# A gated convolution's contraction: four token tiles together instead of three, with copies and turns in another order

**Profiler page.** How to read it: one execution, slowest core, us unless ns; L and a number is a source line. 1 busy time by engine, 2 the same in 40 slices (tenths; PEclk the granted TensorE clock), 3 DMA queues, 4 the chain that set the end, 5 groups by cost and what they waited for, 6 DMA issues and landing times.

```text
span 1031.9 us, 15402 instructions
## 1 busy us (share of the span) xinstructions
PE 985.3 (95%) x6360; PEld 884.9 (86%) x6360; DVE 459.4 (45%) x707; ACT 295.2 (29%) x535; POOL 143.6 (14%) x124
## 2 busy tenths in 40 slices
PE   5699987999999999999999999999999999999998
PEld 4587876889999999999999999999898897997996
DVE  5676766555232232222322322224378196293490
ACT  2245545543111111111111111114244244153341
POOL 4542533000000000000000000000014033042041
PEclk9799998999999999999999999999999999999999
DMA  8969566442200200102002011052020200201001
GB/s 287 383 241 348 183 242 245 161 166 62 92 1 1 93 1 32 62 1 91 0 0 91 0 34 59 1 153 83 21 92 1 92 31 31 91 0 41 21 1 62
DMA packets 41400, 92.72 MB, mean 90 GB/s; under 512 B 6912, under 2 KB 7040, under 8 KB 41088
## 3 DMA queue, kind: packets, MB, share of 16 engines
q1 hardware_dynamic: 37312, 82.08, 22.8%
q10 hardware_dynamic: 3456, 6.29, 1.6%
q0 software_dynamic: 576, 3.55, 0.9%
HBM read 66.74 MB, written 25.17 MB: 89 GB/s over the span
## 4 chain that ended last, share of the span: by engine, by line
PE 65%; issue 19%; POOL 6%; DMA 5%; DVE 2%; SPq 1%; ACT 1%; POOLq 0%; ACTq 0%; DVEq 0%
PE ps L829 26%; PE ps L844 26%; POOL g_lo L1260 6%; PE ps L562 5%; DMA k_win<-in_k 4%; PE ps L1204 2%; PE ps L526 2%; PE ps L553 2%; PE ps L536 1%; PE ps L818 1%; DMA mix_in<-mix_scratch 1%; SPq L280 0%; DMA y_scratch<-u_sb 0%; DVE k_win L229 0%; PE ps L619 0%
## 5 line engine op out<-in xcount | busy, mean ns | idle before, releaser
L829 PE MATMUL ps<-un_hi,w 128*128 128x384 f32 x1024 | 285.8, 339 | 1.6 <-ACT mix_sb L403 1.6
L844 PE MATMUL ps<-w,h_hi 128*128 128x512 f32 x768 | 241.1, 395 | 0.0
L805 DVE SCALAR_TENSOR_TENSOR h_lo<-ps,h_hi 128x384 fp32r<-128x384 f32 x128 | 71.2, 556 | 280.0 <-ACT h_hi L744 280.0
L829 PEld LDWEIGHTS ps<-un_hi,w 128*128 128x128 f32 x1024 | 187.2, 188 | 6.2 <-ACT mix_sb L403 1.8
L829 PE MATMUL ps<-un_lo,w 128*128 128x384 f32 x512 | 171.8, 336 | 0.0
L744 ACT ACTIVATE h_hi<-ps 128x384 fp32r<-128x384 f32 x128 | 62.9, 492 | 375.6 <-PE ps L829 375.6
L844 PEld LDWEIGHTS ps<-w,h_hi 128*128 128x128 f32 x768 | 144.0, 188 | 27.5
L844 PE MATMUL ps<-w,h_lo 128*128 128x512 f32 x384 | 149.4, 389 | 0.9 <-DVE h_lo L805 0.9
L1194 PE MATMUL ps<-y_hi,v 128*128 128x384 f32 x512 | 130.7, 334 | 0.8 <-issue 0.8
L1204 PE MATMUL ps<-v,g_hi 128*128 128x512 f32 x384 | 118.7, 390 | 0.0
L1159 DVE SCALAR_TENSOR_TENSOR conv<-h_pad,taps,conv 128x768 f32<-128x768 f32 x64 | 100.5, 1571 | 2.3
(11 more groups left out here) (96 smaller groups left out, 1053.9 us busy)
## 6 DMA issues: line engine op xcount, KB each, us to landing
v_win<-in_v SPq DMA_DIRECT2D x48, 260.0 KB, 5.5
k_win<-in_k SPq DMA_DIRECT2D x48, 256.0 KB, 5.6
w_raw<-in_moe_w SPq DMA_DIRECT2D x16, 512.0 KB, 3.7
q_sb<-in_q SPq DMA_DIRECT2D x24, 256.0 KB, 4.8
mix_scratch<-mix_sb ACTq DMA_DIRECT2D x24, 256.0 KB, 6.6
u_sb<-x_scratch SPq DMA_DIRECT2D x8, 768.0 KB, 4.6
mix_in<-mix_scratch SPq DMA_DIRECT2D x8, 768.0 KB, 6.3
y_scratch<-u_sb SPq DMA_DIRECT2D x8, 768.0 KB, 3.6
```

Of the source, the lines that this page charges most:

```text
L805: nc.vector.scalar_tensor_tensor(out=h_lo[:, m % 2, :], in0=ps[:, BH + m % 2, 0:HALF], scalar=0.0, in1=h_hi[:, m % 2, :].bitcast(F32), op0 ...
L829: last = nc.tensor.matmul(ps[:, BH + m % 2, 0:HALF], w[:, cols], x[:, par, c, :], start=(k == 0), stop=(k == 3 * ND - 1))
L844: last = nc.tensor.matmul(ps[:, BACC[s], :], h[:, m % 2, cols], w, start=(m == 0 and j == 0), stop=(m == M1T - 1 and j == 2))
```

**Old kernel.**

| What | Value |
|---|---|
| median of 3 runs | 1035.6 us (1033.51 to 1036.22) |
| the profiled execution, its own time | 1034.05 us |
| its span | 1031.9 us |
| TensorE matmul busy | 985.3 us (95%) |
| VectorE, ScalarE, GpSimd busy | 459.4, 295.2, 143.6 us |
| granted TensorE clock, mean | 0.99 |
| first expansion matmul of the stage starts at | 748.8 us |
| the chain's last stretch of matmuls (L1204) | 20.71 us, 90 matmuls |
| copy of a token tile (L1134) | 0.60 us, 24 times |
| store of a token tile, issue to landing | 2.0 us (median), 3.8 us (longest) |
| third turn of the first batch: turn starts, low half is done | 798.09 us, 800.05 us |

**Computes.**

```python
def _moe2_ref(x, w_in, conv_w, w_out):          # x (4, 768, 512), d_ff 1024, 3 taps
    h = np.maximum(x @ w_in, 0.0)
    hp = np.concatenate([zeros, h, zeros], axis=1)            # one position at each end
    conv_out = np.zeros_like(h)
    for k in range(3):
        conv_out += conv_w[k][None, None, :] * hp[:, k:k + S, :]
    gate = 1.0 / (1.0 + np.exp(-conv_out))
    return (h * gate @ w_out).astype(np.float32)
```

**Patch.** Token tiles 0 to 3 are contracted together, in banks 0, 1, 4 and 2 (bank 2 belongs to the expansions), and tiles 4 and 5 alone, in banks 0 and 1. The fifth and sixth turns move into the middle of those two. ScalarE's copies and splits stand in a new order, and two waits are added on TensorE.

```diff
-    BH, BT, BACC = (2, 6), 5, (0, 1, 4)
+    BH, BT = (2, 6), 5
+    BACC, TOGETHER = (0, 1, 4, 2, 0, 1), 4
@@ ScalarE
-                for s in range(4):
-                    if not last:
+                for word in "upper0 upper1 upper2 keep0 keep1 upper3 keep2 keep3 upper4 keep4 upper5 keep5".split():
+                    step, s = word[:-1], int(word[-1])
+                    if step == "keep":
+                        keep_out(b, s)
+                    elif not last:
                         upper(b + 1, s)
-                for t in range(TILES):
-                    keep_out(b, t)
-                    if not last and t in (2, 3):
-                        upper(b + 1, t + 2)
@@ TensorE
+                if not first:
+                    pe.wait_ge(o_kept, b * TILES - 2)
                 for m in range(M2T):
                     expand(b, m)
                 if not first:
                     pe.wait_ge(o_kept, b * TILES)
+                pe.wait_ge(relu_done, b * M2T + M2T - 1)
                 for m in range(M2T):
                     pe.wait_ge(g_lo_ready, b * M2T + m + 1)
-                    for t in range(3):
+                    for t in range(TOGETHER):
                         done = contract(t, m)
                         if m == M2T - 1:
                             done.then_inc(o_done, 1)
                     if not last and m >= M2T - 4:
                         turn(b + 1, m - M2T + 4)
-                for t in range(3, TILES):
-                    pe.wait_ge(o_kept, b * TILES + t - 2)
+                for t in range(TOGETHER, TILES):
+                    pe.wait_ge(o_kept, b * TILES + t - TOGETHER + 1)
                     for m in range(M2T):
                         done = contract(t, m)
+                        if not last and m == 3:
+                            turn(b + 1, t)
                     done.then_inc(o_done, 1)
-                    if not last and t < TILES - 1:
-                        turn(b + 1, t + 1)
```

More of the change, by code:

```diff
@@ L1133, in keep_out @@
                 act.wait_ge(st_o[t % 3], 16 * (2 * b + t // 3))
-            nc.scalar.activation(o_sb[:, t % 3, :], ps[:, BACC[t % 3], :], ACT.Copy).then_inc(o_kept, 1)
+            nc.scalar.activation(o_sb[:, t % 3, :], ps[:, BACC[t], :], ACT.Copy).then_inc(o_kept, 1)
         return weights, upper, relu, gate, gated_upper, keep_out
@@ L1203, in contract @@
             for j, (g, w) in enumerate(((g_lo, wo_hi), (g_hi, wo_lo), (g_hi, wo_hi))):
-                last = nc.tensor.matmul(ps[:, BACC[t % 3], :], g[:, m, cols], w,
+                last = nc.tensor.matmul(ps[:, BACC[t], :], g[:, m, cols], w,
                                         start=(m == 0 and j == 0), stop=(m == M2T - 1 and j == 2))
```

**Forecast.** TensorE was taken to bound the last stage. Three removed waits, 4.3 + 2.1 + 0.8 = 7.2 us, less a little for small new gaps, gave 6.6 us gained: 1029.0 us predicted, range 1026.8 to 1032.0.

**After the run.** Change in run time: -0.58%.

| | before | after |
|---|---|---|
| median, 7 runs each | 1033.5 us (1030.4 to 1036.2) | 1028.3 us (1025.4 to 1029.4) |
| ratio, 95% interval | | 0.9942 (0.9926 to 0.9958) |
| the profiled execution, its own time | 1034.05 us | 1029.38 us |
| its span | 1031.9 us | 1027.3 us |
| TensorE matmul busy | 985.3 us | 984.5 us |

A forecast was written before the change was run, and what follows sets the result against it.

The forecast's parts named there:

- The copy that frees a bank: Before the fourth token tile, TensorE's wait for ScalarE's copy of bank 0 should vanish: 1.43 us three times, 4.3 us.
- The second turn: It comes 0.6 to 0.9 us late in three batches; a fourth tile per pass removes this, about 2.1 us.
- The wait in the last batch: TensorE awaits the last g_lo, 0.76 us; seven passes longer by 0.69 us each cover it, 0.8 us in the sum.
- Small new gaps: A little taken off the 7.2 us sum for new gaps, leaving 6.6 us gained.
- The last turn: It stands 2.7 us ahead of the next expansion; its split takes 2.0 us from the turn's start, 1 us to spare.
- the strongest way to no gain: Fourth tile's copy waits for its store, holding later splits; stalls over 2 us in three batches, ending at about 1036.5 us.

**Why the prediction was right, and what its account of the causes lacked.**

The forecast was a gain of 6.6 us and a time of 1029.0 us. Measured were a gain of 6.0 us (4.3 to 7.6) and 1028.3 us. The main cause of the gain is that TensorE, which sets the pace of the last stage, no longer waits inside it: the stage went from 280.02 to 272.90 us, 7.12 us, with the same matmuls. Most of that, 4.2 us, comes from ScalarE copying the finished token tile out ahead of the split of the fourth turn. The sum of the forecast, before a deduction, was 7.2 us.

- **The copy that frees a bank, 4.3 us expected.** The forecast said that TensorE waits because ScalarE splits the fourth turn first and copies the bank afterwards, 1.43 us in each of three batches. Right in size and place. With that one copy moved ahead in the kernel before, and three tiles still together, the stage took 275.79 us, 4.23 us less. With the copies put back behind in the changed kernel it took 277.20 us, 4.30 us more. The forecast also named the longer pass of four tiles, by which the bank is final 2.1 us before the turn; it is not needed for this term.
- **The second turn, 2.1 us expected.** In the trace of the kernel before it lost 0.65 to 0.67 us three times, 2.0 us; the 0.6 to 0.9 us of the forecast reached too high. The reason given, that the split of the first turn waits behind the last channel tile's gate, is right as far as it goes: with one tap of the convolution left out, the kernel before took 277.17 us, 2.85 us less, and this wait was gone along with the last batch's. What it lacked is a second late input in the same place. With three tiles together, the copies early and the turns moved one channel tile later, the second turn was on time, but TensorE then waited 0.43 us per batch for the seventh channel tile's g_lo, and the stage took 275.13 us. So moving the turns keeps a third of this term and loses two thirds of it again. The fourth tile in each pass covers both inputs, and this is what the bank taken from the expansions buys: with the tap left out, three tiles in this order took 272.84 us, and the changed kernel 272.90 us, as with all taps.
- **The wait in the last batch, 0.8 us expected.** The size was right (0.76 us, and none after). The tile was misnamed, here and in the heading of the rows it was read from, as the last one. After the wait 90 matmuls follow, which is two passes of three tiles (9 each) and three lone tiles (24 each), so it was the seventh channel tile of eight, and six longer passes stand ahead of it, not seven.
- **Small new gaps, 0.6 us taken off.** There were none: TensorE waits for nothing in the stage after its entry, and the full sum of 7.2 us is what the stage shows (7.12). That 6.6 us lies nearer to the 6.0 us measured end to end is chance.
- **The last turn, one microsecond to spare.** In the first batch its low half was done at 818.96 us and the expansion began at 820.20 us: 1.24 us.
- **The store that might hold up the fourth copy, the strongest way to no gain.** It did so once, in the last batch, for 0.8 us, and no engine waited for that copy. With the copies put back behind the split such waits came four times, 5.2 us in all and 1.7 us at the longest, and TensorE waited for none of them.
- **From stage to time.** The measured 6.0 us and the stage's 7.1 us agree within the interval. The time up to the MLP's first matmul varied between traces from 188.9 to 197.1 us with the same code there, and that blurs the end-to-end figure. Part of the good hit on 1029.0 us is luck: the median of the kernel before fell from 1035.6 us in 3 runs to 1033.5 us in 7, and the same 6.6 us taken from 1033.5 would have given 1026.9 us.

How such waits are read matters for their price. TensorE's idle time ahead of the fourth token tile is 1.18 us in its row, and the start-to-start times give 1.43 us. The difference is the turn ahead of it: its row lasts 0.60 us, though an unhindered matmul starts 0.35 us after the turn does, so 0.25 us of the wait are recorded as busy. The list of waits has the three for the copy as 3.5 us and the three for the second turn as 1.3 us, 4.8 us in all, where 6.3 us were to be had. The Trainium skill, in "Perfetto Trace Analysis", section "Identifying the Most-Contended Engine", warns that matmul busy time is a poor measure of how close TensorE is to its limit, since matmuls are pipelined. The trace agrees: in the last stage before, matmuls were busy for 274.5 of 280.0 us, which leaves 5.5 us idle, and yet 7.1 us could be taken out; the busy time itself fell to 272.9 us with the same matmuls.

**What to carry to other kernels.**

When a saturated engine waits for a buffer to be freed, look first at what the freeing engine does just ahead of that copy: here one moved instruction was worth 4.2 of 7.1 us, without another buffer. Where two inputs are due at the same point, removing the wait for one shows the other; find when each is ready before pricing it. Longer passes over ready tiles give a lagging producer time at no cost, if a bank can be had while its usual user rests. Price a gap on TensorE from start to start, and compare stages in the trace when an earlier stage wanders by more than the effect.

**What the runs showed of the hardware.**

VectorE's chain was slower beside GpSimd's subtractions, which make g_lo. These two rows are the same pair of convolution passes on VectorE in the kernel before, the first with GpSimd idle and the second beside the subtraction in the last row:

```profile
825.69 2.07 DVE L1159 SCALAR_TENSOR_TENSOR conv<-h_pad,taps,conv 128x768 f32<-128x768 f32 x2
...
834.01 3.54 DVE L1159 SCALAR_TENSOR_TENSOR conv<-h_pad,taps,conv 128x768 f32<-128x768 f32 x2
```
```profile
834.86 1.87 POOL L1260 TENSOR_TENSOR g_lo<-conv,g_hi 128x768 fp32r<-128x768 f32 x1 [37.91 <-ACT g_hi L1128]
```

The pair takes 1.47 us longer, and it ends at 837.55 us, 0.82 us after GpSimd ends at 836.73 us, a little less than one pass alone needs (1.02 us). The Trainium skill, in "SBUF — State Buffer", section "SBUF: two separate sides", says that VectorE with two SBUF inputs and a GpSimd instruction that reads SBUF exclude each other for a whole instruction. These rows agree with it, up to those 0.2 us. Without the 1.47 us, VectorE's 4.97 us for a channel tile would be about 3.5 us (an estimate from these rows), under TensorE's 4.16 us; no run took the subtraction away from it.

With one tap of the convolution left out, the delay moved to another instruction. The gating product takes 2.60 us where it took 0.95 us; GpSimd's subtraction now runs beside it, from 773.12 to 774.99 us:

```profile
773.20 2.60 DVE L1163 TENSOR_TENSOR conv<-h_pad,conv 128x768 f32<-128x768 f32 x1
775.77 0.62 DVE L1156 TENSOR_SCALAR conv<-h_pad,taps 128x768 f32<-128x768 f32 x1
776.42 1.02 DVE L1158 SCALAR_TENSOR_TENSOR conv<-h_pad,taps,conv 128x768 f32<-128x768 f32 x1
```

So leaving out 32 passes of 1.57 us on average took only 27 us off VectorE's busy time (459.4 to 432.2 us), 0.85 us each. The period of a channel tile on VectorE still fell from 4.97 to 4.16 us, TensorE's own pace in the expansions, which was enough.

What makes the time ahead of the MLP vary by 8 us was not tried and stays open.
